# Softmax of the first four tiles with ScalarE reading the scores from PSUM, head by head

### What does this kernel compute?

```python
B, H, S, D = 8, 8, 576, 64
k_p = k.reshape(B, H, S // 8, 8, D).mean(axis=3)      # 72 pooled rows
v_p = v.reshape(B, H, S // 8, 8, D).mean(axis=3)
scores = (1 / np.sqrt(D)) * np.matmul(q, k_p.transpose(0, 1, 3, 2))
scores = scores - np.max(scores, axis=-1, keepdims=True)
attn = np.exp(scores)
attn = attn / (np.sum(attn, axis=-1, keepdims=True) + 1e-09)
x = np.matmul(attn, v_p)                              # to rows of H * D = 512
h = x @ w_in;  x = (h / (1 + np.exp(-h))) @ w_out     # 4608 x 512, hidden 2048
h = x @ w_in2; out = (h * np.clip(h + 3, 0, 6) / 6) @ w_out2
```

### What was edited?

In the first four tiles the maximum is taken negated (`top_first`), and ScalarE reads each head's 72 scores from PSUM, adds the negated maximum as bias, takes the exponential and gives the row sum as second result: eight activations per tile. VectorE no longer subtracts and no longer sums; `norm_first` inverts the sum and scales. The factor 1/sqrt(D)/8 moves from the exponential to the copies of the transposed keys, for all tiles. The score banks are now freed by the exponentials, and TensorE's wait for all of them comes before the second tile's values product.

```diff
--- before.py
+++ after.py
@@ -20,6 +20,8 @@
 NB = B * S // BLK
 GH = H // 2
 HP = P // 2
+
+SCALE = float(D) ** -0.5 / POOL

@@ -945,11 +947,11 @@
                 first_values(0)
                 keep_warm(acc[1], FILL[1])
                 first_turn(2)
+                pe.wait_ge(first_s_read, 2 * FIRST)
                 first_values(1)
                 first_turn(3)
                 first_values(2)
                 first_queries(FIRST)
-                pe.wait_ge(first_s_read, 2 * FIRST)
                 sum_k_next(0)
                 first_values(3)

@@ -1103,8 +1105,8 @@
                     if t == 1:
                         act.wait_ge(s_done, 2 * CT)
                     src = ab[0][:, :NK * SP].rearrange("p (j r) -> p j r", r=SP)
-                    nc.scalar.copy(kt[:D, :, :SP], src[:D])
-                    nc.scalar.copy(kt[D:, :, SP:], src[D:]).then_inc(bank_read[0], 1)
+                    nc.scalar.activation(kt[:D, :, :SP], src[:D], ACT.Copy, scale=SCALE)
+                    nc.scalar.activation(kt[D:, :, SP:], src[D:], ACT.Copy, scale=SCALE).then_inc(bank_read[0], 1)
                 elif kind == "qt":
                     rows = ROWS[t % CT]
                     n = t - CT
@@ -1121,7 +1123,7 @@
                     else:
                         for bank in banks_of(("s", t)):
                             act.wait_ge(bank_read[bank], BEFORE["s", t, bank] + 1)
-                    nc.scalar.activation(p_sb[:rows, t % CT], p_sb[:rows, t % CT], ACT.Exp, scale=float(D) ** -0.5 / POOL)\
+                    nc.scalar.activation(p_sb[:rows, t % CT], p_sb[:rows, t % CT], ACT.Exp)\
                         .then_inc(exp_done, 1)
                 elif kind == "pt":
                     rows = ROWS[t % CT]
@@ -1167,10 +1169,16 @@
                         .then_inc(first_qt_copied, 1)

                 def exp(c):
-                    rows = ROWS[c]
-                    act.wait_ge(first_s_read, 2 * c + 2)
-                    nc.scalar.activation(p_sb[:rows, c % CT], p_sb[:rows, c % CT], ACT.Exp, scale=float(D) ** -0.5 / POOL)\
-                        .then_inc(exp_done, 1)
+
+                    for h in range(H):
+                        if h % GH == 0:
+                            act.wait_ge(max_done, 2 * c + h // GH + 1)
+                        if c >= 2 and h == 0:
+                            act.wait_ge(p_ready, c - 1)
+                        last = nc.scalar.activation(p_sb[:, c, h], first_s_banks[c][h // GH][:, h % GH * SP:(h % GH + 1) * SP],
+                                                    ACT.Exp, bias=smax[:, c % 2, h:h + 1], accum_out=ssum[:, c % 2, h:h + 1])
+                        if h % GH == GH - 1:
+                            last.then_inc(first_s_read, 1)

                 def copy_p(c):
                     for g in range(2):
@@ -1189,8 +1197,8 @@
                 copy_q(0)
                 act.wait_ge(kt_done, 1)
                 src = acc[1][:, :NK * SP].rearrange("p (j r) -> p j r", r=SP)
-                nc.scalar.copy(kt[:D, :, :SP], src[:D]).then_inc(first_kt_copied, 1)
-                nc.scalar.copy(kt[D:, :, SP:], src[D:]).then_inc(first_kt_copied, 1)
+                nc.scalar.activation(kt[:D, :, :SP], src[:D], ACT.Copy, scale=SCALE).then_inc(first_kt_copied, 1)
+                nc.scalar.activation(kt[D:, :, SP:], src[D:], ACT.Copy, scale=SCALE).then_inc(first_kt_copied, 1)
                 copy_q(1)
                 copy_q(2)
                 exp(0)
@@ -1445,6 +1453,27 @@
                 dve.wait_ge(w_rounded, ph * NP + p + 1)
                 nc.vector.tensor_tensor(w_lo[:, p], w_raw[:, p], w_hi[:, p].bitcast(fp32), ALU.subtract).then_inc(w_split, 1)

+            def top_first(tile):
+
+                for g in range(2):
+                    dve.wait_ge(s_done, 2 * tile + g + 1)
+                    if tile >= 2 and g == 0:
+                        dve.wait_ge(first_s_read, 2 * (tile - 1))
+                    nc.vector.tensor_reduce(smax[:, tile % 2, GH * g:GH * (g + 1)],
+                                            first_s_banks[tile][g][:, :GH * SP].rearrange("p (h r) -> p h r", r=SP),
+                                            AX.X, ALU.max, negate=True).then_inc(max_done, 1)
+
+            def norm_first(tile):
+
+                part = ssum[:, tile % 2]
+                dve.wait_ge(first_s_read, 2 * (tile + 1))
+                nc.vector.tensor_scalar(part, part, float(POOL), POOL * 1e-9, ALU.mult, ALU.add).then_inc(den_done, 1)
+                dve.wait_ge(den_done, tile + 1)
+                nc.vector.reciprocal(part, part).then_inc(inv_done, 1)
+                dve.wait_ge(inv_done, tile + 1)
+                nc.vector.tensor_tensor(p_sb[:, tile], p_sb[:, tile],
+                                        part.unsqueeze(2).to_broadcast([P, H, SP]), ALU.mult).then_inc(p_ready, 1)
+
             def shift(tile, s_banks, read):
                 rows = ROWS[tile % CT]
                 for g in range(2):
@@ -1462,9 +1491,9 @@
             def norm(tile):
                 rows = ROWS[tile % CT]
                 part = ssum[:rows, tile % 2]
-                dve.wait_ge(exp_done, tile + 1)
+                dve.wait_ge(exp_done, tile - FIRST + 1)
                 nc.vector.tensor_reduce(part, p_sb[:rows, tile % CT], AX.X, ALU.add).then_inc(sum_done, 1)
-                dve.wait_ge(sum_done, tile + 1)
+                dve.wait_ge(sum_done, tile - FIRST + 1)
                 nc.vector.tensor_scalar(part, part, float(POOL), POOL * 1e-9, ALU.mult, ALU.add).then_inc(den_done, 1)
                 dve.wait_ge(den_done, tile + 1)
                 nc.vector.reciprocal(part, part).then_inc(inv_done, 1)
@@ -1483,15 +1512,14 @@
                     dve.wait_ge(k_loaded[j], 16)
                     src = k_first[:, 2 * j:2 * j + 2].rearrange("r h (i d) -> r h d i", i=POOL)
                     nc.vector.tensor_reduce(k_pool[:, 0, 2 * j:2 * j + 2, :], src, AX.X, ALU.add).then_inc(first_pooled, 1)
-                read = (first_s_read, first_s_read)
-                shift(0, first_s_banks[0], read)
-                shift(1, first_s_banks[1], read)
-                norm(0)
-                shift(2, first_s_banks[2], read)
-                norm(1)
-                shift(3, first_s_banks[3], read)
-                norm(2)
-                norm(3)
+                top_first(0)
+                top_first(1)
+                norm_first(0)
+                top_first(2)
+                norm_first(1)
+                top_first(3)
+                norm_first(2)
+                norm_first(3)
                 split_w(0, 0)
                 first_block()
```

### What does the profiler show before the change?

The page is one execution under the profiler, slowest core; times in us unless marked ns, Lnnn a source line. Parts: engine busy times, 40 slices in busy tenths (PEclk is TensorE's granted clock), DMA queues, the critical chain, the costliest instruction groups (busy, mean ns, idle before and its releaser), DMA issues.

```text
span 1663.7 us, 33470 instructions
## 1 busy us (share of the span) xinstructions
PE 1628.3 (98%) x13970; PEld 1596.4 (96%) x13970; DVE 1299.0 (78%) x1981; ACT 738.6 (44%) x956; POOL 382.3 (23%) x495
## 2 busy tenths in 40 slices
PE   9899999999999899999999899999999999999998
PEld 8799999999999899999999899999999899999998
DVE  6786776677677798888888877776778898888896
ACT  4454444344344555555555544444443433333342
POOL 4866644442004300000003611111115300000000
PEclk8899999999999999999999999999999999999999
DMA  8455654565245433333345333333335433344441
GB/s 207 143 150 169 190 172 140 174 182 155 106 155 190 165 127 127 127 127 127 129 134 188 121 127 127 139 129 127 127 140 203 165 127 127 127 132 134 141 138 66
DMA packets 140310, 240.58 MB, mean 145 GB/s; under 512 B 49536, under 2 KB 75136, under 8 KB 140160
## 3 DMA queue, kind: packets, MB, share of 16 engines
q1 hardware_dynamic: 90416, 222.33, 39.6%
q10 hardware_dynamic: 49744, 16.13, 3.8%
HBM read 134.61 MB, written 103.81 MB: 143 GB/s over the span
## 4 chain that ended last, share of the span: by engine, by line
PE 84%; DVE 9%; POOL 3%; DMA 2%; ACT 1%; issue 1%; SPq 0%; DVEq 0%; POOLq 0%; ACTq 0%
PE acc L664 4%; PE acc L665 4%; PE acc L666 4%; PE zw L742 4%; PE zw L744 4%; PE zw L743 4%; PE acc L742 4%; PE acc L743 4%; PE acc L744 4%; PE xy L664 4%; PE zw L664 4%; PE zw L665 4%; PE zw L666 4%; PE att L664 3%; PE att L665 3%; PE att L666 3%
## 5 line engine op out<-in xcount | busy, mean ns | idle before, releaser
L1071 ACT ACTIVATE g_hi<-g_raw 128x1792 fp32r<-128x1792 f32 x144 | 244.2, 1696 | 164.7 <-DVE g_raw L1346 164.7
L1356 DVE TENSOR_TENSOR g_lo<-g_raw,g_hi 128x1792 fp32r<-128x1792 f32 x144 | 292.2, 2029 | 3.6 <-ACT g_hi L1071 3.5
L566 POOL TENSOR_TENSOR w_raw<-w_raw 128x256 f32<-128x256 f32 x32 | 28.3, 885 | 516.8 <-DMA w_raw<-in_moe_w_in_dram 328.8
L1322 DVE SCALAR_TENSOR_TENSOR h_buf<-h_relu,h_buf 128x1024 f32<-128x1024 f32 x64 | 83.6, 1307 | 54.3 <-ACT h_relu L1096 53.0
L1065 ACT ACTIVATE g_raw<-g_raw 128x1024 f32<-128x1024 f32 x72 | 76.1, 1058 | 108.0 <-DMA g_raw<-hidden 107.7
L1096 ACT ACTIVATE h_relu<-h_buf,half 128x1024 f32<-128x1024 f32 x64 | 73.7, 1151 | 98.1 <-DVE h_buf L1314 98.0
L594 POOL TENSOR_TENSOR kv_stage<-kv_stage 72x256 f32<-72x256 f32 x104 | 82.1, 790 | 130.4 <-DMA kv_stage<-in_v_dram 76.2
L1340 DVE TENSOR_TENSOR g_raw<-g_raw 128x256 f32<-128x256 f32 x144 | 62.3, 432 | 61.6 <-ACT g_raw L1065 38.2
L1314 DVE TENSOR_TENSOR h_buf<-zw,u 128x512 f32<-128x512 f32 x72 | 49.4, 688 | 58.8 <-PE zw L666 58.7
L664 PE MATMUL xy<-xr_hi,w_hi 128*128 128x256 f32 x288 | 92.4, 321 | 1.5 <-DVE h_buf L1314 1.5
L664 PE MATMUL att<-xr_hi,w_hi 128*128 128x256 f32 x288 | 82.7, 287 | 7.7 <-DVE w_lo L1446 5.5
(11 more groups left out here) (247 smaller groups left out, 6525.4 us busy)
## 6 DMA issues: line engine op xcount, KB each, us to landing
hidden<-h_buf SPq DMA_DIRECT2D x144, 512.0 KB, 3.0
g_raw<-hidden SPq DMA_DIRECT2D x144, 512.0 KB, 3.4
first_layer_t<-y_out SPq DMA_DIRECT2D x18, 512.0 KB, 4.7
x_raw<-first_layer_t SPq DMA_DIRECT2D x9, 1024.0 KB, 6.0
out_dram<-y_out SPq DMA_DIRECT2D x18, 512.0 KB, 4.3
w_raw<-in_moe_w_in_dram SPq DMA_DIRECT2D x16, 512.0 KB, 5.8
w_raw<-in_moe_w_out_dram SPq DMA_DIRECT2D x16, 512.0 KB, 6.1
kv_stage<-in_v_dram SPq DMA_DIRECT2D x56, 144.0 KB
```

Of the source, the lines that this page charges most:

```text
L1071: nc.scalar.activation(g_hi[slot(n)][:], g_raw[slot(n)][:], ACT.Copy).then_inc(g_rounded, 1)
L1322: nc.vector.scalar_tensor_tensor(h, h_relu[:, m % 2 if m > NP else 0], 1.0, h, ALU.min, ALU.mult).then_inc(h_swished, 1)
L1356: nc.vector.tensor_tensor(g_lo[slot(n)][:], g_raw[slot(n)][:], g_hi[slot(n)][:].bitcast(fp32), ALU.subtract)\
```

### How fast was the old version?

| what | value |
|---|---|
| time, median of 3 runs | 1658.33 us (1657.92 to 1660.83) |
| time of the profiled execution | 1665.54 us |
| its span | 1663.7 us |
| TensorE matmul busy | 1628.3 us (98%) |
| VectorE busy | 1299.0 us (78%) |
| ScalarE busy | 738.6 us (44%) |
| GpSimd busy | 382.3 us (23%) |
| share of TensorE in the chain that ended last | 84% |
| share of VectorE in it | 9% |

### What happened to the run time?

New time over old: 1.0017, so close to no change.

The changed kernel takes 1662.36 us, median of 20 runs (1658.6 to 1664.23), against 1659.18 us for the kernel before over 20 runs (1656.91 to 1663.07). The ratio is 1.0017, 95% interval 1.0011 to 1.0023: slower by 2.8 us by the ratio (the medians are 3.2 us apart), and clear of zero.

A forecast was written before the change was run, and what follows sets the result against it. TensorE's order, with its waits for transfers and later 5.2 us for GpSimd, was taken to let little of VectorE's saving reach the end. The sum was 1658.3 + 0.9, about 1659.0 us, range 1654.0 to 1663.0.

The forecast's parts named there:

- no clear change as the likeliest case: Whole kernel: time within 0.2% of before, chance 0.58; faster by over 0.2% had 0.18, slower 0.24.
- the sum had 0.9 us: Whole kernel: 1658.3 us plus 0.9 us for the later third values product, about 1659 us.
- the 4 us left to either side for the clock: TensorE's clock falling at 30 us: staying full would save about 4 us, falling earlier would cost as much.
- Little of the 6.6 us taken from VectorE reaches the end: First four tiles, 12.9 to 30 us: VectorE loses 6.6 us of subtractions and row sums, little of it shortening the kernel.
- ScalarE's time per head: Softmax of the first four tiles: 0.25 to 0.35 us per short activation, 2.0 to 2.8 us per tile.
- the opposite case: ScalarE's short activations take 0.17 us, TensorE loses its idle stretches, clock holds: about 1654 us; faster by over 0.2%, 0.18.
- the bound of 0.20 us: ScalarE's short activations: a 128x1 activation's 0.20 us taken as the bound from below for a 128x72 one with a sum.
- The second tile's transposes start near 23.3 us whatever the softmax does: TensorE's order: value sums waiting for transfers and two blocks of filling transposes hold this start near 23.3 us.
- The third values product starts 0.9 us later, and the shift reaches the end: TensorE, before at 30.8 us: 0.9 us later at 0.3 us per head, reaching the end nearly whole through GpSimd's work.
- The clock: TensorE's granted clock falls to a mean of 0.58 at 30 us; about 4 us gained or lost either way.

### Why was the prediction right, and which of its steps were not?

The prediction was 1659.0 us in a range of 1654.0 to 1663.0 us, with no clear change as the likeliest case. Measured were 1662.36 us, inside the range but near its upper edge, a loss of 0.17% (0.11 to 0.23%). The value is within the 0.2% that it called the same, but the interval reaches past it. Of the 3.2 us between the medians the sum had 0.9 us. That the time lies in the range is owed to the 4 us left to either side for the clock, and so in part to luck.

**The main cause** of the measured loss is ScalarE's new work on the fourth tile. Its eight activations with their eight readings of the sum take 2.38 us where one exponential took 0.68 us, and they stand in ScalarE's order ahead of the copies of transposed probabilities that the third values product needs (the third tile's probabilities times the pooled values). With that tile alone put back to the old way the ratio to before is 1.0 (0.9991 to 1.001), and the kernel is 3.5 us faster than the changed one by the medians, 2.7 us by the means; with its activations doubled the ratio is 1.0037, 2.4 us slower than the changed one. The loss comes in two ways: the third values product starts later, and TensorE's wait for it lowers the clock in more of the runs, which seems the larger part (below). The other three tiles, done the new way, cost nothing that shows.

**Little of the 6.6 us taken from VectorE reaches the end:** right. They became waits: VectorE waits 6.4 us for ScalarE between 12 and 32 us.

**ScalarE's time per head:** right. Forecast 0.25 to 0.35 us, 2.0 to 2.8 us per tile; measured about 0.30 us and 2.38 us. The 0.17 us of the opposite case did not come: the sum is read by an instruction of its own, which starts 0.2 us behind its activation. That case also lay under the bound of 0.20 us that the prediction itself had set.

**The second tile's transposes start near 23.3 us whatever the softmax does:** wrong. They start at 24.13 us, where the kernel before had 23.31 us and, with only the scale moved, 23.86 us in one execution each. The copy of the fourth tile's queries stands behind the first tile's eight pairs and starts at 16.90 instead of 15.32 us, and TensorE waits 1.3 us for it. That cost nothing: the kernel with only the fourth tile put back has the same wait and runs at the time of before.

**The third values product starts 0.9 us later, and the shift reaches the end:** right in kind, and the size fits. At full clock up to there, it started at 30.31 us with the softmax of before (only the scale moved) and at 31.25 us with the changed one (the wait filled), 0.9 us apart; but these are single executions, and the one of the kernel before had 30.79 us. Doubling the fourth tile's activations moved it by 2.2 us and the median by 2.4 us, with all its runs at a low clock; against the changed kernel's runs at a low clock it is 2.4 us too.

**The clock:** this is the step that failed. The prediction priced it as luck to either side, a gain of 4 us or a loss of the same, and put nothing for it into the sum. But the change moves its odds. Over the runs, TensorE's mean granted clock was at or below 0.992 in 12 of 48 of the kernel before and in 15 of 20 of the changed one; the means are 0.9937 and 0.9914. The cause is the wait of 1.15 us before the third values product: with seven filling transposes in it, none of 11 runs was that low, and with the fourth tile put back, which removes the wait, 2 of 11 were. With the seven transposes the kernel was 1.4 us faster by the medians, 0.5 us by the means. In the kernel before, taking 2 us of filling transposes away brought all of 11 runs to 0.991 or below and cost 3.1 us, though ScalarE had nothing more to do.

The Trainium skill, page "TensorE: Matmul & The Clock Gate", Part 1, says that the clock is granted by how busy TensorE has been lately, and that the state is either 1.2 or 2.4 GHz. By that rule idle time costs clock; the rows agree: the clock fell to half at 33.3 us, behind a stretch of 2 us with 0.85 us of work.

**What stays open** is the exact split. A line through all runs (one offset for each kernel, one slope) gives 0.72 us for each 0.001 of mean clock, so 1.7 us by the clock for 0.0023 less, and 0.5 us by the path, of 2.2 us between the means. The changed kernel's own runs say the same: its five above 0.992 have a mean of 1659.3 us, only 0.3 us over the 36 such runs of the kernel before, and its 15 others one of 1662.6 us, 3.3 us more. So the larger part goes by the clock. The filling transposes, which restored the clock, gave back only 0.5 to 1.4 us and left a ratio of 1.0011 (1.0002 to 1.002). Either the path is worth more, or the filling itself costs time; with the clock full in both, the kernel with them was 2.0 us slower than the changed one without them, and no run shows where. A half-clock stretch also cost less when it came later: the split behind which GpSimd begins came 4.2 us later than at full clock with the softmax of before (clock fell at 30.2 us, 43.16 against 38.98 us), and 2.2 us later with the changed one (fell at 33.3 us, 42.17 against 39.93 us), from one execution each. So the two parts don't simply add. Both come from the same 2.38 us of ScalarE: putting the tile back removed both.

### What carries over to other kernels?

Moving work from a full engine to one with time to spare pays only if the receiving engine's next instructions are not waited for: read what stands behind the new work in its order, not its busy share. A reduction as second result was not free on ScalarE; here each one brought an instruction of its own, and eight small pairs took 3.5 times as long as one large exponential. A short wait of TensorE near other waits can be worth more than its length, by the odds of a half-clock stretch: here the changed kernel's runs at a low clock took 3.3 us more than its others, and the wait was 1.15 us; when a kernel's runs lie some us apart, list each run's clock, since two profiles alone can point the wrong way.

### What did the runs show of the hardware that was not expected?

- Leaving sixteen useless transposes out of an otherwise unchanged kernel made it 3.1 us slower, mean clock 0.9898 against 0.9935 in the same set of runs.
- With the softmax as before, the clock from 34 to 48 us is in one execution at half for nearly all of it and in another full: a mean of 0.53 in the profiled execution of the kernel before, 1.00 in that of the same kernel with only the scale moved.
- The small activations did not overlap away: the reading of the sum, 0.20 us long, starts 0.2 us after its activation of 0.33 us, and the next activation 0.1 us after the reading, about 0.30 us per pair. In the second and third tile the records are longer (means of 0.42 to 0.45 us and 0.31 to 0.34 us), but the pairs still start about 0.30 us apart, so the length of a record is not its price.
